# Fillers in SBUF that shift the buffers of a kernel for attention and two feed-forward layers to multiples of 2048 bytes

## The chip, the cores and the metric

The kernel runs on one core of a Trainium2 chip. The metric is the device time of one execution in microseconds (us); lower is better. Below, PE is TensorE's matmul, PEld its load of weights (the operand that stays in the array), DVE is VectorE, ACT is ScalarE, POOL is GpSimd, and SP is the engine that issues all transfers.

## What is computed

An attention of 12480 tokens (128 features) over 32 inducing points in two stages, and then two feed-forward layers of 128 by 2048 by 128:

```
h   = mab(I, x)                       # softmax over 12480 tokens
x   = mab(x, h)                       # softmax over 32 rows
h1  = x @ w_in1;  x = max(0.01 * h1, h1) @ w_out1
h2  = x @ w_in2;  y = (h2 * sigmoid(1.702 * h2)) @ w_out2
```

All inputs and outputs are float32. The two layers are nearly all of the arithmetic.

## The kernel before

**Tiling.** The tokens are worked on in 25 chunks of 512 (four quarters of 128 rows; the last chunk has 192). A chunk passes 16 tiles of 128 hidden features in each layer. Numbers are split into a high and a low part in the type fp32r, so that each product takes three matmuls: high weights by low data, low weights by high data, high by high. Every matmul of the main loop takes 128 by 128 weights and streams a moving tile of 128 partitions by 512 columns of 4 bytes, that is 2048 bytes in each partition.

**Main loop.** `iteration(i, half)` writes 16 steps `p` for each engine. One step on TensorE is, in this order, ten matmuls, each with its own load of weights:

- L554, L555, L556: the way out of layer 1. They stream `relu_lo`, `relu_hi`, `relu_hi` against `w_out1_hi`, `w_out1_lo`, `w_out1_hi`.
- L572: the way into layer 1 (folded with the attention). It streams `a_stack` against `g_stack`.
- L602, L603, L604: the way out of layer 2. They stream `gelu_lo`, `gelu_hi`, `gelu_hi` against `w_out2_hi`, `w_out2_lo`, `w_out2_hi`.
- L625, L626, L627: the way into layer 2. They stream `y_lo`, `y_hi`, `y_hi` against `w_in2_hi`, `w_in2_lo`, `w_in2_hi`.

Once a chunk one more matmul (L560, `a_stack` against `d_stack`) and four transposes (L531, 128 columns each, which prepare the next chunk) stand between the steps. The layers run one chunk apart, so the loop begins with a stretch in which only layer 1 is at work, and ends with one in which only layer 2 is. In each step ACT makes `relu_hi` (L703), `gelu` (L722) and `gelu_hi` (L723) from PSUM, and DVE makes `relu_lo` (L837) and `gelu_lo` (L868). `relu_*` and `gelu_*` have four slots of 2048 bytes, used in turn; `y_*` and `a_stack` have two. The weights of tile `f` begin 512 bytes times `f` behind the start of their buffer.

**Before the loop.** SP loads `x` twice (`x_blk` in blocks of tokens, part of `x_t` transposed) and then the weights, in one queue; TensorE turns the rest of `x` and does the first attention stage as the blocks land.

**Places in SBUF.** `sb(name, shape, dtype)` gives out addresses in the order of the calls, one buffer behind the other. In each partition, before the change, the buffers that TensorE reads in the main loop begin here (bytes, and the rest on division by 2048):

| buffers | first begins at | rest by 2048 |
|---|---|---|
| `w_out1_hi`, `w_out1_lo`, `g_stack`, `d_stack` | 16512 | 128 |
| `gelu_hi`, `gelu_lo`, `y_hi`, `y_lo` (in the room of `x_t`, which is used before them) | 119584 (`x_t`) | 800 |
| `w_in2_hi`, `w_in2_lo`, `w_out2_hi`, `w_out2_lo`, `relu_hi`, `relu_lo`, `a_stack` (in the room of `x_blk`) | 169504 (`x_blk`) | 1568 |

The order of the work is written out by hand; no scheduler moves it.

Of the kernel before, what the change touches and what calls it, by code (L numbers as in the profile page):

```python
# [30 lines left out]
def attention_moe_kernel(nc, x_transposed, x_blocks, inducing_transposed, w_in1, w_in1_blocks,  # L31
                         w_out1, w_in2, w_out2, out_chunks):
    fp32 = mybir.dt.float32
# [9 lines left out]
    N = x_transposed.shape[1]  # L43
# [29 lines left out]
    ctx = ExitStack()  # L73
    with ctx:
        def sb(name, shape, dtype, stack=ctx):
            return stack.enter_context(nc.sbuf_tensor(name, shape, dtype))
# [2 lines left out]
            return ctx.enter_context(nc.semaphore(name))  # L79


        w_out1_hi = sb("w_out1_hi", [128, HIDDEN], fp32r)
        w_out1_lo = sb("w_out1_lo", [128, HIDDEN], fp32r)
        g_stack = sb("g_stack", [128, HIDDEN], fp32r)
# [30 lines left out]
        pack = sb("pack", [BLOCK, QUARTERS, 4, M], fp32)  # L115


        early = ExitStack()
        x_t = sb("x_t", [128, N], fp32, early)
        x_blk = sb("x_blk", [BLOCK1, BLOCKS1 * QUARTERS * C], fp32, early)  # L120
# [7 lines left out]
        y_lo = sb("y_lo", [128, 2, TOK], fp32r)  # L128
        out_sb = sb("out_sb", [128, 2, TOK], fp32)
        sb("rest_of_x_t", [128, N - (3 * DEPTH + 7) * TOK], fp32)  # L130

        w_in2_hi = sb("w_in2_hi", [128, HIDDEN], fp32r)
        w_in2_lo = sb("w_in2_lo", [128, HIDDEN], fp32r)
# [783 lines left out]
```

How the kernel before makes its waits and increments, by code:

```python
        @block.sync  # L306
# [11 lines left out]
                    cols = tokens(GROUPS1[g])  # L318
                    sp.dma_start(x_t_q[:, :, cols], x_t_dram[:, :, cols]).then_inc(x_t_loaded[g], 16)
            sp.dma_start(w_out1_sb[:, :], w_out1).then_inc(w_out1_loaded, 16)
            sp.dma_start(w_in1_blk[:, :], w_in1_blocks).then_inc(w_in1_blk_loaded, 16)
            sp.dma_start(w_in1_sb[:, :], w_in1).then_inc(w_in1_loaded, 16)
            sp.dma_start(w_in2_sb[:, :], w_in2).then_inc(w_in2_loaded, 16)
            sp.dma_start(w_out2_sb[:, :], w_out2).then_inc(w_out2_loaded, 16)
            for t in range(CHUNKS):
                sp.wait_ge(out_copied, t + 1)
                held = out_sb[:, t % 2, 0:chunk_tokens(t)].rearrange("c (q r) -> c q r", q=QUARTERS)
                for first, end in stores(t):
                    b = first // BLOCK1
                    block_out = out_chunks[b, :, :].rearrange("c (q r) -> c q r", q=QUARTERS)
                    sp.dma_start(block_out[:, :, first - b * BLOCK1:end - b * BLOCK1],
                                 held[:, :, first - t * BLOCK:end - t * BLOCK]).then_inc(out_stored[t % 2], 16)
            for half in range(2):
                sp.wait_ge(out_stored[half], 16 * sum(len(stores(t)) for t in range(half, CHUNKS, 2)))
# [1 line left out]
        @block.gpsimd  # L338
# [13 lines left out]
            nc.gpsimd.memset(minus_hi[:, :], 0.0).then_inc(const_steps, 1)
            pool.wait_ge(const_steps, 3 + QUARTERS)
            nc.gpsimd.memset(minus_hi[M:2 * M, :], -1.0)
```

## Time and profile before

| | us |
|---|---|
| median of 3 runs | 995.94 |
| lowest and highest | 995.73, 996.66 |
| the profiled execution, its own time | 997.15 |
| its span, first to last instruction | 995.0 |
| PE busy | 974.9 |
| ACT, DVE, POOL busy | 674.2, 621.6, 30.7 |

The profile is of one execution. Its span is 2.15 us shorter than its own time; what lies around the span is the launch and the end. PE is counted as busy from the start of a matmul to a modelled end, which lies beyond the start of the next matmul. What a matmul costs in a stream is therefore read from one start to the next, called spacing below, and not from the duration that a row gives.

### The profile page before, as it was taken

How to read it: one execution, taken by the hardware profiler on the slowest of the kernel's cores; microseconds unless marked ns; L12 is line 12 of the kernel's file. 1: busy time of each engine (PE TensorE's matmuls, PEld its weight loads, DVE VectorE, ACT ScalarE, POOL GpSimd, SP SyncE). 2: the span in 40 equal slices, each digit the busy share in tenths (PEclk: the TensorE clock that was granted, in tenths of full speed). 3: DMA queues.
4: the chain of work that ended last, by engine and by line, in shares of the span. 5: the costliest groups of instructions: out<-in, count | busy, mean ns of one | idle time of the engine just before them, and what ended most of it. 6: DMA issues, size and time to landing. Idle time of an engine off the chain costs nothing.

```text
span 995.0 us, 13754 instructions
## 1 busy us (share of the span) xinstructions
PE 974.9 (98%) x4651; PEld 786.8 (79%) x4651; DVE 621.6 (62%) x1136; ACT 674.2 (68%) x1314; POOL 30.7 (3%) x42
## 2 busy tenths in 40 slices
PE   7798999999999999999999999999999999999998
PEld 4556888888888888888888888888888888888887
DVE  2278666666666666666666666666666675675654
ACT  3356777676676776766766766767767667667676
POOL 0092000000000000000000000000000000000000
PEclk9799999999999999999999999999999999999999
DMA  9900000000000000000000000000000000000000
GB/s 206 304 1 1 1 11 1 11 11 1 11 11 0 11 11 0 11 11 0 11 11 0 11 11 0 11 11 0 11 11 0 11 11 0 11 11 1 12 11 15
DMA packets 31924, 19.36 MB, mean 19 GB/s; under 512 B 26307, under 2 KB 30659, under 8 KB 30779
## 3 DMA queue, kind: packets, MB, share of 16 engines
q1 hardware_dynamic: 31899, 19.03, 7.5%
q8 instruction: 16, 0.26, 0.1%
q14 instruction: 9, 0.07, 0.0%
HBM read 12.63 MB, written 6.39 MB: 19 GB/s over the span
## 4 chain that ended last, share of the span: by engine, by line
PE 93%; DMA 3%; DVE 2%; SPq 1%; issue 0%; ACT 0%; DVEq 0%
PE ps L556 9%; PE ps L602 9%; PE ps L627 9%; PE ps L555 9%; PE ps L604 9%; PE ps L603 9%; PE ps L626 9%; PE ps L625 9%; PE ps L554 9%; PE ps L572 9%; DMA x_blk<-x_blocks 3%; PE ps L531 1%; DVE relu_lo L837 1%; PE ps L560 1%; SPq L313 1%; PE ps L432 0%
## 5 line engine op out<-in xcount | busy, mean ns | idle before, releaser
L868 DVE TENSOR_TENSOR gelu_lo<-gelu,gelu_hi 128x512 fp32r<-128x512 f32 (+1 forms) x400 | 271.3, 678 | 314.2 <-ACT gelu_hi L723 311.7
L722 ACT ACTIVATE gelu<-ps 128x512 f32<-128x512 f32 (+1 forms) x400 | 236.0, 590 | 262.1 <-PE ps L627 260.6
L837 DVE SCALAR_TENSOR_TENSOR relu_lo<-ps,relu_hi 128x512 fp32r<-128x512 f32 (+1 forms) x400 | 268.2, 671 | 10.1 <-ACT relu_hi L703 10.1
L703 ACT ACTIVATE relu_hi<-ps 128x512 fp32r<-128x512 f32 (+1 forms) x400 | 237.6, 594 | 9.6 <-PE ps L572 7.7
L723 ACT ACTIVATE gelu_hi<-ps 128x512 fp32r<-128x512 f32 (+1 forms) x400 | 232.8, 582 | 0.0
L554 PE MATMUL ps<-relu_lo,w_out_hi 128*128 128x512 f32 (+1 forms) x400 | 157.7, 394 | 2.7 <-DVE relu_lo L837 2.7
L556 PE MATMUL ps<-relu_hi,w_out_hi 128*128 128x512 f32 (+1 forms) x400 | 157.7, 394 | 0.0
L555 PE MATMUL ps<-relu_hi,w_out_lo 128*128 128x512 f32 (+1 forms) x400 | 155.8, 389 | 0.0
L572 PE MATMUL ps<-a_stack,g_stack 128*128 128x512 f32 (+1 forms) x400 | 155.6, 389 | 0.0
L602 PE MATMUL ps<-gelu_lo,w_out_hi 128*128 128x512 f32 (+1 forms) x399 | 154.7, 388 | 0.0
L627 PE MATMUL ps<-y_hi,w_in_hi 128*128 128x512 f32 (+1 forms) x400 | 154.6, 387 | 0.0
L604 PE MATMUL ps<-gelu_hi,w_out_hi 128*128 128x512 f32 (+1 forms) x400 | 154.0, 385 | 0.0
L603 PE MATMUL ps<-gelu_hi,w_out_lo 128*128 128x512 f32 (+1 forms) x400 | 153.9, 385 | 0.0
L626 PE MATMUL ps<-y_hi,w_in_lo 128*128 128x512 f32 (+1 forms) x400 | 153.9, 385 | 0.0
L625 PE MATMUL ps<-y_lo,w_in_hi 128*128 128x512 f32 (+1 forms) x400 | 153.9, 385 | 0.0
L554 PEld LDWEIGHTS ps<-relu_lo,w_out_hi 128*128 128x128 f32 x400 | 75.1, 188 | 20.7 <-DVE relu_lo L837 6.1
L572 PEld LDWEIGHTS ps<-a_stack,g_stack 128*128 128x128 f32 x400 | 75.1, 188 | 18.4 <-DVE g_stack L787 0.8
L602 PEld LDWEIGHTS ps<-gelu_lo,w_out_hi 128*128 128x128 f32 x399 | 75.2, 188 | 18.0 <-DVE gelu_lo L868 0.2
L603 PEld LDWEIGHTS ps<-gelu_hi,w_out_lo 128*128 128x128 f32 x400 | 75.2, 188 | 16.0
L556 PEld LDWEIGHTS ps<-relu_hi,w_out_hi 128*128 128x128 f32 x400 | 74.9, 187 | 16.3
L604 PEld LDWEIGHTS ps<-gelu_hi,w_out_hi 128*128 128x128 f32 x400 | 75.2, 188 | 15.5
L625 PEld LDWEIGHTS ps<-y_lo,w_in_hi 128*128 128x128 f32 x400 | 75.1, 188 | 15.5
(95 smaller groups left out, 576.0 us busy)
## 6 DMA issues: line engine op xcount, KB each, us to landing
x_blk<-x_blocks SPq DMA_DIRECT2D x4, 960.0 KB, 15.9
w_out_sb<-w_out SPq DMA_DIRECT2D x2, 1024.0 KB, 28.9
w_in_sb<-w_in SPq DMA_DIRECT2D x2, 1024.0 KB, 30.2
x_blk<-x_blocks SPq DMA_DIRECT2D x8, 240.0 KB, 5.8
w_in_blk<-w_in_blocks SPq DMA_DIRECT2D x1, 1024.0 KB, 31.6
x_t<-x_transposed SPq DMA_DIRECT2D x1, 960.0 KB, 23.0
out_chunks<-out_sb SPq DMA_DIRECT2D x3, 240.0 KB, 2.7
out_chunks<-out_sb SPq DMA_DIRECT2D x3, 224.0 KB, 2.6
```

What stands on the lines that cost most here:

```text
L554: nc.tensor.matmul(y, w_tile(w_out1_hi, f), relu_lo[:, f % DEPTH, 0:n], start=(f == 0), stop=False)
L555: nc.tensor.matmul(y, w_tile(w_out1_lo, f), relu_hi[:, f % DEPTH, 0:n], start=False, stop=False)
L556: last = nc.tensor.matmul(y, w_tile(w_out1_hi, f), relu_hi[:, f % DEPTH, 0:n], start=False, stop=False)
L572: nc.tensor.matmul(ps[:, h1_bank(i, p), 0:n], w_tile(g_stack, p), a_stack[:, half, 0:n], start=True, stop=True).then_inc(h1_ready, 1)
L602: nc.tensor.matmul(out, w_tile(w_out2_hi, f), gelu_lo[:, f % DEPTH, 0:n], start=(f == 0), stop=False)
L603: nc.tensor.matmul(out, w_tile(w_out2_lo, f), gelu_hi[:, f % DEPTH, 0:n], start=False, stop=False)
L604: last = nc.tensor.matmul(out, w_tile(w_out2_hi, f), gelu_hi[:, f % DEPTH, 0:n], start=False, stop=(f == TILES - 1 and not hi_first))
L625: nc.tensor.matmul(h2, w_tile(w_in2_hi, f), y_lo[:, y_half, 0:n], start=True, stop=False)
L626: nc.tensor.matmul(h2, w_tile(w_in2_lo, f), y_hi[:, y_half, 0:n], start=False, stop=False)
L627: nc.tensor.matmul(h2, w_tile(w_in2_hi, f), y_hi[:, y_half, 0:n], start=False, stop=True).then_inc(h2_ready, 1)
L837: nc.vector.scalar_tensor_tensor(out=relu_lo[:, p % DEPTH, 0:n], in0=ps[:, h1_bank(i, p), 0:n], scalar=0.0, in1=relu_hi[:, p % DEPTH, 0:n] ...
L868: nc.vector.tensor_tensor(gelu_lo[:, f % DEPTH, 0:n], gelu[:, f % DEPTH, 0:n], gelu_hi[:, f % DEPTH, 0:n].bitcast(fp32), ALU.subtract).the ...
```

## The change

A helper `align` takes a buffer that nothing reads or writes, large enough to bring the next buffer to a multiple of `HOME` = 2048 bytes. It stands at three places: ahead of `w_out1_hi` (1920 bytes), ahead of `x_t` (1376 bytes), and ahead of `w_in2_hi` (1280 bytes). After it all buffers of the table above begin at a multiple of 2048. `x_blk` begins at 172800 in place of 169504, since it stands behind `x_t` without a filler. The weights as loaded (`w_in1_sb` and the like) and the small buffers between `d_stack` and `pack` shift by 1920 bytes. No instruction is added, taken out or moved on any engine.

```diff
+        def align(name, used, stack=ctx):
+            sb(name, [128, (-used % HOME) // 4], fp32, stack)
+        HOME = 2048
+        align("to_home0", 16512)
         w_out1_hi = sb("w_out1_hi", [128, HIDDEN], fp32r)
...
         pack = sb("pack", [BLOCK, QUARTERS, 4, M], fp32)
+        align("to_home1", 121504)
         early = ExitStack()
         x_t = sb("x_t", [128, N], fp32, early)
...
         sb("rest_of_x_t", [128, N - (3 * DEPTH + 7) * TOK], fp32)
+        align("to_home2", 4 * N)
         w_in2_hi = sb("w_in2_hi", [128, HIDDEN], fp32r)
```

## Rows read from the trace of the kernel before

**Rows 1.** The page: busy time; granted clock and data rate by slices; chain.

```profile
PE 974.9 (98%) x4651; PEld 786.8 (79%) x4651; DVE 621.6 (62%) x1136; ACT 674.2 (68%) x1314; POOL 30.7 (3%) x42
...
PEclk9799999999999999999999999999999999999999
...
GB/s 206 304 1 1 1 11 1 11 11 1 11 11 0 11 11 0 11 11 0 11 11 0 11 11 0 11 11 0 11 11 0 11 11 0 11 11 1 12 11 15
...
PE 93%; DMA 3%; DVE 2%; SPq 1%; issue 0%; ACT 0%; DVEq 0%
```

**Rows 2.** Stretches of one chunk: length, busy time of PE, PEld, DVE, ACT, POOL; clock.

```profile
146.92:184.31 37.39, 37.39 (x167) 30.60 (x166) 23.98 (x44) 26.29 (x50) 0.00 (x0) 1.00 0.04 8
...
907.60:945.00 37.40, 37.40 (x167) 30.37 (x166) 23.28 (x43) 25.64 (x52) 0.00 (x0) 1.00 0.03 8
```

**Rows 3.** Matmuls by line, 499.80 to 519.95 us: count; busy us, mean ns; idle.

```profile
L556 PE MATMUL ps<-relu_hi,w_out_hi 128*128 128x512 f32 x9 | 3.6, 400 | 0.0
L555 PE MATMUL ps<-relu_hi,w_out_lo 128*128 128x512 f32 x9 | 3.5, 394 | 0.0
L572 PE MATMUL ps<-a_stack,g_stack 128*128 128x512 f32 x9 | 3.5, 394 | 0.0
L554 PE MATMUL ps<-relu_lo,w_out_hi 128*128 128x512 f32 x9 | 3.5, 392 | 0.0
L627 PE MATMUL ps<-y_hi,w_in_hi 128*128 128x512 f32 x9 | 3.5, 391 | 0.0
L625 PE MATMUL ps<-y_lo,w_in_hi 128*128 128x512 f32 x9 | 3.5, 389 | 0.0
L626 PE MATMUL ps<-y_hi,w_in_lo 128*128 128x512 f32 x9 | 3.5, 389 | 0.0
L602 PE MATMUL ps<-gelu_lo,w_out_hi 128*128 128x512 f32 x9 | 3.5, 389 | 0.0
L603 PE MATMUL ps<-gelu_hi,w_out_lo 128*128 128x512 f32 x9 | 3.5, 389 | 0.0
L604 PE MATMUL ps<-gelu_hi,w_out_hi 128*128 128x512 f32 x9 | 3.5, 389 | 0.0
```

**Rows 4.** L555 alone there: duration min/median/max, first and last start.

```profile
L555 PE MATMUL ps<-relu_hi,w_out_lo x9: 394/394/394, 500.4 to 518.8; 128*128 128x512 f32 x9
```

**Rows 5.** Instructions in order of time, two L554 eight steps apart: start, duration.

```profile
500.21 0.39 PE L554 MATMUL ps<-relu_lo,w_out_hi 128*128 128x512 f32 x1
...
518.56 0.39 PE L554 MATMUL ps<-relu_lo,w_out_hi 128*128 128x512 f32 x1
```

**Rows 6.** By line, 95.6 to 98.7 us, where other engines stand at other places.

```profile
L572 PE MATMUL ps<-a_stack,g_stack 128*128 128x512 f32 x3 | 1.2, 394 | 0.0
L556 PE MATMUL ps<-relu_hi,w_out_hi 128*128 128x512 f32 x2 | 0.8, 400 | 0.0
...
L627 PE MATMUL ps<-y_hi,w_in_hi 128*128 128x512 f32 x2 | 0.8, 391 | 0.0
```

**Rows 7.** In order of time: where ACT stands when L556 starts, twice.

```profile
96.66 0.57 ACT L703 ACTIVATE relu_hi<-ps 128x512 fp32r<-128x512 f32 x1
96.71 0.40 PE L556 MATMUL ps<-relu_hi,w_out_hi 128*128 128x512 f32 x1
...
500.41 0.60 ACT L722 ACTIVATE gelu<-ps 128x512 f32<-128x512 f32 x1 [0.72 <-PE ps L627]
...
500.68 0.40 PE L556 MATMUL ps<-relu_hi,w_out_hi 128*128 128x512 f32 x1
```

**Rows 8.** In order of time, layer 1 alone: two matmuls eleven apart.

```profile
86.22 0.39 PE L554 MATMUL ps<-relu_lo,w_out_hi 128*128 128x512 f32 x1
...
88.80 0.40 PE L572 MATMUL ps<-a_stack,g_stack 128*128 128x512 f32 x1
```

**Rows 9.** In order of time, layer 2 alone: two matmuls fourteen apart.

```profile
975.75 0.39 PE L602 MATMUL ps<-gelu_lo,w_out_hi 128*128 128x512 f32 x1
...
978.92 0.39 PE L604 MATMUL ps<-gelu_hi,w_out_hi 128*128 128x512 f32 x1
```

**Rows 10.** The chain of waits, 10 to 62 us: start, us, what.

```profile
9.78 26.80 DMA x_blk<-x_blocks
```

## The prediction

> **What bounds the kernel now.** I read the page first. PE is busy for 98% of the span, and the chain of work that ended last lies on PE for 93% of it [rows 1]. The other engines wait for TensorE: in one chunk of the main loop, 37.39 us, DVE works for 23.98 and ACT for 26.29 [rows 2]. The granted clock is 1.00 there, which is the upper of TensorE's two levels, 2.4 GHz. So the time is the number of matmuls times their spacing, and the change can only pay through the spacing, since it alters no instruction.
>
> The second view is the list of matmuls by line over nine steps in the middle of the loop [rows 3]. The ten lines of a step stream the same shape, and yet their durations differ: 392, 394, 400 and 394 ns in L554, L555, L556 and L572, but 389 in the other six, save L627 with 391. A duration contains a modelled tail. Eight steps take 518.56 - 500.21 = 18.35 us [rows 5], so a step of ten takes 2294 ns. The ten durations add up to 3921, so the tail is (3921 - 2294) / 10 = 163 ns, and the spacings are about 229, 231, 237 and 231 for the first four lines (I call them class A) and 226 to 228 for the other six (class B). At 2.4 GHz, 512 columns at one a cycle take 213.3 ns. Every matmul thus loses some 13 ns to something, and class A 2 to 11 ns more.
>
> The third look was for what this loss hangs on. It does not hang on what ACT and DVE are doing: near 96 us ACT stands elsewhere against TensorE (L556 starts as ACT goes from L723 to L703, and at 500.68 while ACT is in L722 [rows 7]), and the durations are the same to the nanosecond, 394, 400 and 391 [rows 3, 6]. It does not hang on the slot or on the tile of weights: L555 shows 394/394/394 over nine steps [rows 4], in which the moving tile takes all four slots and the weights nine places 512 bytes apart, some across a multiple of 2048. It goes with the class: with layer 1 alone, eleven matmuls take 88.80 - 86.22 = 2.58 us, 234.5 ns each [rows 8]; with layer 2 alone, fourteen take 978.92 - 975.75 = 3.17 us, 226.4 ns each [rows 9]. The classes do the same arithmetic in the same way. What differs is where their operands lie.
>
> **The change part by part.** Class A streams tiles that begin 1568 past a multiple of 2048 against weights that begin 128 past one; class B streams from 800 against weights at 1568. Steps of 512 do not count, by L555, so only rests by 512 or less can matter: class A has the moving tile at 32 and weights at 128, class B 288 and 32. The distance from weights to moving tile is 1440 in class A, which is not a multiple of 64, and 768 in class B, counted the other way, which is a multiple of 256. The change brings all to 0, a distance of 0: on any scale from 64 to 256 bytes that is class B's case. So I take it that a matmul whose two operands begin at the same place of such a line runs at class B's spacing, and that all ten will.
>
> The mixed pairs fit roughly. While L627 streams, the weights of L554, which lie in class A's place, are being loaded, and it takes 2 ns more than its class. L572 streams a class A tile while class B's weights are loaded, and still has 394: so the moving tile or its own weights count for more than the next weights.
>
> The sum: if all ten lines show 389, a step loses 3 + 5 + 11 + 5 + 2 = 26 ns. The steps in which both layers are at work run from about 98.6 to 945 us; at 37.4 us a chunk of 16 steps [rows 2], that is 22.6 chunks or 362 steps, and 362 x 26 ns = 9.4 us. To this come the layer-1 stretch (some 34 matmuls at 8 ns, 0.3 us) and L560 (22 of them at about 10 ns, 0.2 us): 9.9 us in all. The four transposes and L560 between the steps cost 37.39 - 16 x 2.294 = 0.69 us a chunk and are left as they are; they read `pack` and `ident`, whose shift by 1920 is a multiple of 64. All of it lies on the path, since nothing else is late: a step would take 2268 ns, while ACT needs 26.29 / 16 = 1.64 us of it and DVE 1.50 [rows 2]. In the last chunk's stretch, from 945 us on, I count nothing.
>
> The other engines read and write the same buffers. Their durations can change by the place too, but they have over a quarter of each step free, and TensorE would not wait. I cost that at nothing; the cover is 0.65 us a step.
>
> The loads of `x` also get another place: `x_blk` from 1568 past a multiple of 2048 to 768 (from 32 to 0 past a multiple of 64), `x_t` from 800 to 0. They are on the chain for 26.80 us at the start [rows 10], at 206 GB/s in the first slice of the span, against 304 in the second, in which mostly weights land, whose buffers already begin at a multiple of 64 [rows 1]. If the place were the reason, the load could shrink to 26.80 x 206 / 304 = 18.2 us, a gain of up to 8.6 us, less what TensorE's own work then holds back. No row excludes a loss of some tenths. `x_blk` also has 120 rows where the weights have 128, and other packets, so the rows do not show that the place is to blame. I take 0 and keep the gain for the low end.
>
> The profiled execution took 997.15 us, 1.21 above the median of 995.94 and 2.15 above its own span of 995.0. Against the profile the sum is 997.15 - 9.9 = 987.2; against the median 995.94 - 9.9 = 986.0, which I forecast. A part of the effect alone (L556 and L627 going to 389, the other three keeping half) would be 18 to 19 ns a step, near 989; so the forecast's own range is 984 to 991.
>
> **The rivals.**
>
> 1. *No change.* The classes differ in more than the rest by 512: class A's weights lie at 16 to 41 KB, far from its moving tiles at 202 KB and above, class B's operands lie within 50 to 85 KB of each other, and the change leaves that as it is. If distance or region makes the class, the time stays at 995.9. For it speaks that L572 keeps 394 although the weights loaded under it lie near. Against it speaks that nothing else in the trace shows a cost of distance. The Trainium skill points the same way: in "SBUF — State Buffer", section "Who interferes with whom", TensorE has two read ports of its own, one for the moving operand and one for weights, and waits on nobody; by that rule no address changes a spacing, and the sum is 0. The trace shows spacings of 226 to 237 for one shape at one clock, which that rule alone does not explain.
>
> 2. *Far more.* If the 13 ns that every matmul loses also come from tiles that begin in the middle of a line, all ten lines gain. The end of it is 213.3 ns: a step of 2133, 161 ns less, 58 us in all, 937 us. Halfway, at 220 ns, a step loses 94 ns, 34 us in all, 962. For it speaks that no operand of class B begins at a multiple of 64 now; against it, that the weights of class A do, and class A is the slower. The Trainium skill, in "TensorE: Matmul & The Clock Gate", section "Back-to-back issue gap", gives 512 columns about 216 ns when warm; an estimate by that page is 362 x 134 ns = 48 us less, near 947. No row here shows a matmul of 512 columns at that spacing.
>
> 3. *Slower.* The place of each operand by itself decides, or a distance of exactly 0 is the bad one: both streams of TensorE, the moving tile and the next weights, then begin at the same place and meet. Class A's weights already begin at a multiple of 64 and class A is slow; after the change all do. If all ten ran as layer 1 alone does, at 234.5 ns, a step would take 2345, 51 ns more, 18.5 us in all, 1014. This wins as soon as the mean of the ten spacings exceeds 229.4. Against it speaks that L555 passes all distances in steps of 512 without a trace of it.
>
> 4. *Only the loads gain.* The spacings stay and the 26.80 us shrink by some us: 988 to 995. It cannot be told from the forecast by time, only by the spacing.
>
> **How the numbers follow.** A measurement of this kernel can tell about 0.2%, 2 us, from no change. The forecast with its own range gets 0.50, no change 0.20, far more 0.12, slower 0.15, the loads alone 0.03. Faster by over 0.2% is 0.50 + 0.12 + 0.03 = 0.65, the same 0.20, slower 0.15. The range leaves out the slower case and the deepest part of "far more", and holds the rest: from 960, just below its halfway point, to 998, the upper end of no change. That leaves out 0.15 and some 0.04.
>
> **What would show it.** Right: the list by line shows 389 in all ten lines over nine steps, a step takes 2.27 us and a chunk 36.97, with DVE and ACT busy as before. Wrong at the class: L554, L555, L556 and L572 still show 392 to 400. Far more: the six lines of class B fall below 389 as well. Slower: they rise towards 397. The loads: the first item of the chain ends earlier than at 36.6 us.

## The result, and the profile after

The changed kernel takes 984.52 us (983.97 to 984.97, 4 runs) against 995.91 us (995.73 to 996.66, 4 runs): a ratio of 0.9883, 95% interval 0.9871 to 0.9895, 11.4 us less. The forecast was 986.0. The profiled execution took 983.97 us with a span of 981.9, so profile against profile the gain is 13.1 us of span.

The page of the changed kernel, busy time and chain, against [rows 1]:

```profile
PE 960.5 (98%) x4651; PEld 784.8 (80%) x4651; DVE 620.7 (63%) x1136; ACT 674.2 (69%) x1314; POOL 30.5 (3%) x42
...
PE 94%; DMA 3%; DVE 2%; SPq 1%; issue 0%; ACT 0%; DVEq 0%
```

The engines do the same work, and TensorE bounds the kernel as before. The matmuls by line, over nine steps in the middle of the loop (490 to 510.4 us; the numbers behind the first bar are busy us and mean ns), answer to [rows 3]. Line numbers are 8 higher: L562, L563, L564 and L580 are the lines of layer 1 that I called class A.

```profile
L633 PE MATMUL ps<-y_lo,w_in_hi 128*128 128x512 f32 x10 | 3.9, 389 | 0.0
L634 PE MATMUL ps<-y_hi,w_in_lo 128*128 128x512 f32 x10 | 3.9, 389 | 0.0
L635 PE MATMUL ps<-y_hi,w_in_hi 128*128 128x512 f32 x9 | 3.5, 389 | 0.0
L562 PE MATMUL ps<-relu_lo,w_out_hi 128*128 128x512 f32 x9 | 3.5, 389 | 0.0
L563 PE MATMUL ps<-relu_hi,w_out_lo 128*128 128x512 f32 x9 | 3.5, 389 | 0.0
L564 PE MATMUL ps<-relu_hi,w_out_hi 128*128 128x512 f32 x9 | 3.5, 389 | 0.0
L580 PE MATMUL ps<-a_stack,g_stack 128*128 128x512 f32 x9 | 3.5, 389 | 0.0
...
L612 PE MATMUL ps<-gelu_hi,w_out_hi 128*128 128x512 f32 x9 | 3.5, 389 | 0.0
```

All ten lines show 389 ns (L610 and L611 too), where layer 1 had 392, 394, 400 and 394 before. Two stretches of one chunk (length, then busy time by engine) answer to [rows 2]: 36.97 us against 37.39, with ACT and DVE busy as before.

```profile
143.41:180.38 36.97, 36.97 (x167) 30.61 (x166) 23.95 (x44) 26.30 (x50) 0.00 (x0) 1.00 0.03 8
882.67:919.63 36.96, 36.96 (x166) 30.47 (x164) 23.91 (x44) 26.30 (x50) 0.00 (x0) 1.00 0.03 8
```

Layer 1 alone, in order of time, answers to [rows 8]: eleven matmuls in 2.50 us, 227 ns each, where it was 234.5.

```profile
84.62 0.39 PE L562 MATMUL ps<-relu_lo,w_out_hi 128*128 128x512 f32 x1
...
87.12 0.39 PE L580 MATMUL ps<-a_stack,g_stack 128*128 128x512 f32 x1
```

The chain's first long item answers to [rows 10]: it ends at 8.65 + 26.54 = 35.19 us, not at 36.58.

```profile
8.65 26.54 DMA x_blk<-x_blocks
```

The span divides in three at two starts of the list in order of time, that of the first four transposes (L531 before) and that of the last matmul on `d_stack` (L560). Before and after:

```profile
61.65 0.33 PE L531 MATMUL ps<-ident,pack 128*128 128x128 f32 x1 [1.43 <-DVE pack L820]
...
974.22 0.28 PE L560 MATMUL ps<-a_stack,d_stack 128*128 128x192 f32 x1
```

```profile
59.18 0.33 PE L539 MATMUL ps<-ident,pack 128*128 128x128 f32 x1 [1.35 <-DVE pack L828]
...
961.14 0.27 PE L568 MATMUL ps<-a_stack,d_stack 128*128 128x192 f32 x1
```

What lies ahead of the first takes 59.18 us, it was 61.65; the loop between them takes 901.96, it was 912.57; the end takes 20.75, it was 20.77. So, profile against profile, 10.6 us came from the loop and 2.5 from what lies ahead of it.

### The profile page after: what moved, and what is told of

It is laid out like the page before. It is cut to its first block, busy times and chain, and to the rows that moved or that the text cites. A ratio compares the mean times of both kernels' runs of the same rounds, so it can differ in the third digit from the quotient of the medians.

```text
span 981.9 us, 13754 instructions
## 1 busy us (share of the span) xinstructions
PE 960.5 (98%) x4651; PEld 784.8 (80%) x4651; DVE 620.7 (63%) x1136; ACT 674.2 (69%) x1314; POOL 30.5 (3%) x42
## 4 chain that ended last, share of the span: by engine, by line
PE 94%; DMA 3%; DVE 2%; SPq 1%; issue 0%; ACT 0%; DVEq 0%
PE ps L610 9%; PE ps L611 9%; PE ps L612 9%; PE ps L635 9%; PE ps L634 9%; PE ps L633 9%; PE ps L562 9%; PE ps L564 9%; PE ps L563 9%; PE ps L580 9%; DMA x_blk<-x_blocks 3%; PE ps L539 1%; DVE relu_lo L845 1%; PE ps L568 1%; SPq L321 0%; PE ps L409 0%
## 5 line engine op out<-in xcount | busy, mean ns | idle before, releaser
L562 PE MATMUL ps<-relu_lo,w_out_hi 128*128 128x512 f32 (+1 forms) x400 | 156.5, 391 | 2.8 <-DVE relu_lo L845 2.8
L610 PE MATMUL ps<-gelu_lo,w_out_hi 128*128 128x512 f32 (+1 forms) x399 | 154.2, 386 | 0.0
L580 PE MATMUL ps<-a_stack,g_stack 128*128 128x512 f32 (+1 forms) x400 | 154.0, 385 | 0.0
L564 PE MATMUL ps<-relu_hi,w_out_hi 128*128 128x512 f32 (+1 forms) x400 | 154.0, 385 | 0.0
L611 PE MATMUL ps<-gelu_hi,w_out_lo 128*128 128x512 f32 (+1 forms) x400 | 153.9, 385 | 0.0
L612 PE MATMUL ps<-gelu_hi,w_out_hi 128*128 128x512 f32 (+1 forms) x400 | 153.9, 385 | 0.0
L563 PE MATMUL ps<-relu_hi,w_out_lo 128*128 128x512 f32 (+1 forms) x400 | 153.9, 385 | 0.0
L562 PEld LDWEIGHTS ps<-relu_lo,w_out_hi 128*128 128x128 f32 x400 | 75.1, 188 | 20.6 <-DVE relu_lo L845 6.1
L580 PEld LDWEIGHTS ps<-a_stack,g_stack 128*128 128x128 f32 x400 | 75.0, 188 | 15.9 <-DVE g_stack L795 0.8
L634 PEld LDWEIGHTS ps<-y_hi,w_in_lo 128*128 128x128 f32 x400 | 75.1, 188 | 15.2
L564 PEld LDWEIGHTS ps<-relu_hi,w_out_hi 128*128 128x128 f32 x400 | 75.1, 188 | 15.1
L612 PEld LDWEIGHTS ps<-gelu_hi,w_out_hi 128*128 128x128 f32 x400 | 75.1, 188 | 15.1
L635 PEld LDWEIGHTS ps<-y_hi,w_in_hi 128*128 128x128 f32 x400 | 75.1, 188 | 15.0
```

The source lines that it names most:

```text
L562: nc.tensor.matmul(y, w_tile(w_out1_hi, f), relu_lo[:, f % DEPTH, 0:n], start=(f == 0), stop=False)
L563: nc.tensor.matmul(y, w_tile(w_out1_lo, f), relu_hi[:, f % DEPTH, 0:n], start=False, stop=False)
L564: last = nc.tensor.matmul(y, w_tile(w_out1_hi, f), relu_hi[:, f % DEPTH, 0:n], start=False, stop=False)
L580: nc.tensor.matmul(ps[:, h1_bank(i, p), 0:n], w_tile(g_stack, p), a_stack[:, half, 0:n], start=True, stop=True).then_inc(h1_ready, 1)
L610: nc.tensor.matmul(out, w_tile(w_out2_hi, f), gelu_lo[:, f % DEPTH, 0:n], start=(f == 0), stop=False)
L611: nc.tensor.matmul(out, w_tile(w_out2_lo, f), gelu_hi[:, f % DEPTH, 0:n], start=False, stop=False)
```

## The experiments

The theory on record: a matmul runs at 226.7 ns if weights and moving tile begin at the same place of some line of 64 to 256 bytes, so their distance decides. The rivals: each operand's own place decides (a multiple of 64, or of the 2048 of the change), or the region of SBUF does. All kernels below compute the same in the same order; they differ in fillers alone (e10 in wider buffers of weights), and the times stand beside runs of the kernel before on the same chip, which took 996.3 to 996.8 us in these sessions.

### All operands 32 past a multiple of 64, and all at a multiple of 64

```diff
+        sb("fill0", [128, 8], fp32)
         w_out1_hi = sb("w_out1_hi", [128, HIDDEN], fp32r)
...
+        sb("fill1", [128, 8], fp32)
         early = ExitStack()
```

The first filler is in e1 alone, the second in both.

e1: 

> Two fillers of 32 bytes, ahead of w_out1_hi and of x_t, in the kernel before. Every operand of the main loop now begins 32 past a multiple of 64 and none at a multiple of 64 or 2048. If the distance between weights and moving tile decides (a multiple of 64), all ten lines show 389 ns and a chunk takes 36.96 us, as in the changed kernel: about 986, with the loads of x as slow as before (chain item of x_blk ending at 36.6 us). If each operand's own place at a multiple of 64 or of 2048 decides, nothing is gained: 392 to 400 in the layer 1 lines or worse, 995.9 or above.

e2: 

> One filler of 32 bytes, ahead of x_t, in the kernel before. Every operand of the main loop begins at a multiple of 64, none at a multiple of 2048 (rests 128, 832, 1600). If the distance by 64 decides, all ten lines show 389 ns and the time is that of the changed kernel, 984.5; x_t and x_blk too begin at a multiple of 64, so the loads gain as there. If the multiple of 2048 decides, the layer 1 lines keep 392 to 400 and the time stays above 993.

Both are slower than the kernel before: e1 1004.27 us, ratio 1.0083 (1.0057 to 1.0109); e2 1003.86 us, ratio 1.0083 (1.0058 to 1.0107). Lines of e1 (numbers 2 higher than before), 499.8 to 520 us, the layer 1 and the layer 2 line that lost most, and one of layer 2 whose duration is as before:

```profile
L558 PE MATMUL ps<-relu_hi,w_out_hi 128*128 128x512 f32 x9 | 3.6, 398 | 0.0
L606 PE MATMUL ps<-gelu_hi,w_out_hi 128*128 128x512 f32 x9 | 3.6, 397 | 0.0
...
L627 PE MATMUL ps<-y_lo,w_in_hi 128*128 128x512 f32 x9 | 3.5, 389 | 0.0
```

The same lines of e2 (numbers 1 higher), and two matmuls of its layer 2 alone, fourteen apart:

```profile
L557 PE MATMUL ps<-relu_hi,w_out_hi 128*128 128x512 f32 x9 | 3.6, 398 | 0.0
L605 PE MATMUL ps<-gelu_hi,w_out_hi 128*128 128x512 f32 x9 | 3.6, 397 | 0.0
...
L626 PE MATMUL ps<-y_lo,w_in_hi 128*128 128x512 f32 x9 | 3.5, 389 | 0.0
```

```profile
981.69 0.39 PE L603 MATMUL ps<-gelu_lo,w_out_hi 128*128 128x512 f32 x1
...
984.87 0.39 PE L605 MATMUL ps<-gelu_hi,w_out_hi 128*128 128x512 f32 x1
```

Three things follow. First, a distance that is a multiple of 64 is not enough: layer 1's is 1472 = 23 x 64 in both. Second, e1 and e2 agree with each other, by line and with loops of 920.62 and 920.64 us, although every operand lies 32 bytes further in e1. So each operand's own place does not matter, only distances do. Third, layer 2's distance is as before, -768, and alone it still runs at 3.18 / 14 = 227 ns; but among the matmuls of layer 1 it no longer does. In the kernel before it kept its speed there; why it did there and not here is not shown.

### Both layers put apart

```diff
+        sb("fill0", [128, 8], fp32)
         w_out1_hi = sb("w_out1_hi", [128, HIDDEN], fp32r)
...
-        align("to_home2", 4 * N)
+        align("to_home2", 4 * N + 32)
```

The first filler also moves all that stands behind it by 32, `x_t` among it.

> The changed kernel with 32 bytes more ahead of w_out1_hi and of x_t: in both layers weights and moving tile are 32 apart by 64 (layer 1: weights 32, tile 0; layer 2: weights 0, tile 32). If the distance decides, all ten lines run near the 234.5 ns that layer 1 alone took in the kernel before: some 397 ns by line, a step of 2.345 us, and 362 x 78 ns = 28 us over the changed kernel, near 1013, slower than the kernel before too. If weights at a multiple of 64 are what was slow, layer 1 shows 389 and layer 2 more. If region or distance in SBUF makes the classes, nothing moves from the changed kernel: 984.5.

It took 1009.94 us, ratio 1.0145 (1.0119 to 1.0172). The ten lines of e4 (numbers 9 higher than before) show 393 to 397 ns; one each of the way out of layer 2, the way out of layer 1 and the way into layer 2:

```profile
L613 PE MATMUL ps<-gelu_hi,w_out_hi 128*128 128x512 f32 x9 | 3.6, 397 | 0.0
L563 PE MATMUL ps<-relu_lo,w_out_hi 128*128 128x512 f32 x9 | 3.6, 397 | 0.0
...
L635 PE MATMUL ps<-y_hi,w_in_lo 128*128 128x512 f32 x9 | 3.6, 396 | 0.0
```

Layer 2 too is slow now, alone as well (233.3 ns). 32 bytes make 25 us against the changed kernel, with no operand moved to another region: this ends the region as a cause.

### The distance a multiple of 256, with no operand at a multiple of 64

```diff
+        sb("fill0", [128, 40], fp32)
         w_out1_hi = sb("w_out1_hi", [128, HIDDEN], fp32r)
...
+        sb("fill1", [128, 24], fp32)
         early = ExitStack()
```

> The kernel before with a filler of 160 bytes ahead of w_out1_hi and one of 96 ahead of x_t. Operands begin at 288, 1056 and 1824 past a multiple of 2048, all 32 past a multiple of 64; the distances from weights to moving tile are 1536 in layer 1 and -768 in layer 2, both multiples of 256. If a distance that is a multiple of 256 is all that is needed, all ten lines show 389 ns, a step takes 2.267 us and the time is that of the changed kernel, near 985. If the operands themselves must begin at a multiple of 2048 (or of 128 or 256), the time stays at or above 996.

It took 986.06 us, ratio 0.9894 (0.9877 to 0.991). A layer 1 line of e6, 300 to 318 us (duration min/median/max):

```profile
L556 PE MATMUL ps<-relu_lo,w_out_hi x8: 389/389/389, 301.8 to 317.9; 128*128 128x512 f32 x8
```

Its loop takes 901.94 us, that of the changed kernel 901.96. The multiple of 2048 is not needed, nor a multiple of 64 for any operand by itself. What it takes more, 1.5 us by the medians and 3.4 by the profiled executions, lies ahead of the loop (62.47 us against 59.18 in the profiles), of which below.

### The change without its first filler

```diff
-        align("to_home0", 16512)
...
-        align("to_home1", 121504)
+        align("to_home1", 119584)
```

> The changed kernel without its first filler: w_out1_hi, w_out1_lo, g_stack and d_stack begin at 128 past a multiple of 2048 again, all else at multiples of 2048. Layer 1's distance is -128. If multiples of 128 are enough, nothing changes: 389 ns in all ten lines, 984.5. If it takes a multiple of 256, layer 1 alone runs near 233 to 235 ns a matmul and the steps of both layers between 2.29 and 2.33 us: 994 to 1008. In both cases layer 2 alone runs at 226.7. The loads keep the places of the changed kernel: if x_blk at a multiple of 256 makes packets of 512 bytes faster, they take 29 ns here too, and 36 to 44 in e6_distance_256.

It took 998.48 us, ratio 1.0017 (1.0004 to 1.003). Lines of u0 (numbers 7 higher than before):

```profile
L561 PE MATMUL ps<-relu_lo,w_out_hi 128*128 128x512 f32 x9 | 3.6, 404 | 0.0
L634 PE MATMUL ps<-y_hi,w_in_hi 128*128 128x512 f32 x9 | 3.6, 396 | 0.0
...
L610 PE MATMUL ps<-gelu_hi,w_out_lo 128*128 128x512 f32 x9 | 3.5, 389 | 0.0
```

128 apart in layer 1 costs the whole gain of the loop and more: 917.95 us. Some 1.6 us of this are not the distance's. In this profile alone the granted clock falls to the lower of its two levels (1.2 GHz) inside the loop, in the stretch in which only layer 1 is at work (the last number but two is the clock); ahead of it TensorE was busy for 13.23 of 15.07 us at the upper level.

```profile
60.32:75.39 15.07, 13.23 (x82) 7.23 (x79) 14.57 (x25) 9.41 (x18) 14.43 (x16) 1.00 0.00 1
75.39:82.22 6.83, 6.66 (x25) 4.42 (x24) 6.04 (x12) 3.00 (x6) 1.29 (x1) 0.50 0.00 0
```

That stretch takes 31.92 us here, and 30.2 to 30.4 in the kernel before, e1, e2, e4, e5 and e9. Without these 1.6 us the loop would still be 3.8 us longer than before. So it takes a multiple of 256; the other two fillers without the first bring the loop nothing.

### Only `g_stack` apart

```diff
+        sb("fill0", [128, 8], fp32)
         g_stack = sb("g_stack", [128, HIDDEN], fp32r)
...
-        align("to_home1", 121504)
+        align("to_home1", 121504 + 32)
```

> The changed kernel with 32 bytes ahead of g_stack: of the ten weights of a step only those of the way into layer 1 (and d_stack) are 32 apart from the moving tile. If what counts is the tile that streams while the weights are being loaded, the matmul ahead of it (the third of the way out of layer 1) leaves 389 ns, since g_stack's weights are loaded under it. If it is the pair in one matmul, the way into layer 1 itself leaves 389. The others can follow, since a matmul that starts late shifts the next. A step takes 2.27 to 2.30 us, the time 985 to 997.

It took 991.36 us, ratio 0.9948 (0.9928 to 0.9968). Lines of e5 (numbers 9 higher), listed by busy time. In the order of the work L564 stands ahead of L565, the third of the way out of layer 1; L581, which uses `g_stack`, comes next, and then L611 and L612.

```profile
L565 PE MATMUL ps<-relu_hi,w_out_hi 128*128 128x512 f32 x9 | 3.6, 396 | 0.0
L612 PE MATMUL ps<-gelu_hi,w_out_lo 128*128 128x512 f32 x9 | 3.5, 393 | 0.0
...
L564 PE MATMUL ps<-relu_hi,w_out_lo 128*128 128x512 f32 x9 | 3.5, 389 | 0.0
...
L611 PE MATMUL ps<-gelu_lo,w_out_hi 128*128 128x512 f32 x8 | 3.2, 395 | 0.0
L581 PE MATMUL ps<-a_stack,g_stack 128*128 128x512 f32 x8 | 3.1, 390 | 0.0
```

In order of time:

```profile
503.49 0.40 PE L565 MATMUL ps<-relu_hi,w_out_hi 128*128 128x512 f32 x1
503.50 0.19 PEld L581 LDWEIGHTS ps<-a_stack,g_stack 128*128 128x128 f32 x1
503.73 0.39 PE L581 MATMUL ps<-a_stack,g_stack 128*128 128x512 f32 x1
```

The trouble begins one matmul ahead of the one that uses `g_stack`, in L565: while its tile streams, `g_stack`'s weights are loaded, and they are in place before L581 starts. L581 itself, whose own pair is 32 apart, shows 390. So the pair that counts is the streaming tile and the weights loaded under it. After one such pair it takes some matmuls until the spacing is back: from start to start 235, 228, 232.5, 231, then 227. Nearly the same row opens layer 1's stretch in the changed kernel, where no pair is apart: 236, 228, 233, 230, then 227. So this row is how a stream settles after a disturbance, and not the mark of a bad pair alone. One bad pair in ten costs 20 ns a step, and its loop takes 910.16 us.

### Other distances

```diff
-        w_out1_hi = sb("w_out1_hi", [128, HIDDEN], fp32r)
+        w_out1_hi = sb("w_out1_hi", [128, HIDDEN + 64], fp32r)[:, 4:HIDDEN + 4]
```

e9 uses fillers of 192 and 96 bytes as above. The line shown is e10's; it does so for all weights of layer 1, and with 2 in place of 4 for those of layer 2.

e9: 

> The changed kernel with 192 bytes more ahead of w_out1_hi and 96 ahead of x_t: the distance is -192, that is 64 by 256, in layer 1 and 96 in layer 2. It fills the table of distances: 0 gave 226.7 ns alone, 32, 160, 192 and 224 gave 233 to 234.3. If only 0 is good, both layers alone run at 233 to 235 ns and the time is near 1005 to 1010. If another distance spares more than 0 does, one of the layers alone runs below 226 ns.

e10: 

> The changed kernel with layer 1's weights 16 bytes and layer 2's weights 8 bytes behind a multiple of 256, the moving tiles at one. If distance has to be a multiple of 256 exactly, both layers alone run at 230 to 235 ns and the time is near 1000 to 1010. If distances below 32 (or below 16) bytes do not count, the layers (or layer 2) alone keep 226.7 and the time is near 985 (or near 996).

e9 took 1005.74 us, ratio 1.0092 (1.0072 to 1.0112), e10 998.19 us, ratio 1.002 (1.0008 to 1.0032). No distance spares more than 0 does, and even 8 bytes count. Layer 1 of e9, 64 apart, was expected at 233 to 235 ns alone and runs at 228.9. Lines of e10 (numbers 8 higher), the worst of layer 1, and one of layer 2:

```profile
L563 PE MATMUL ps<-relu_hi,w_out_lo 128*128 128x512 f32 x5 | 2.0, 398 | 0.0
...
L633 PE MATMUL ps<-y_lo,w_in_hi 128*128 128x512 f32 x5 | 2.0, 392 | 0.0
```

All stretches of one layer alone, by the rest of the distance (moving tile minus weights) by 256; the spacing is the mean over 12 to 21 starts of the list in order of time, behind the first few:

| distance by 256 | ns a matmul, alone | where |
|---|---|---|
| 0 | 226.7 | layer 2 before, e1, e2, u0; both layers after, e6 |
| 32 | 233.3 | layer 2 of e4 |
| 64 | 228.9 | layer 1 of e9 |
| 96 | 233.3 | layer 2 of e9 |
| 128 | 232.4 | layer 1 of u0 |
| 160 | 234.3 | layer 1 before |
| 192 | 233.3 to 233.5 | layer 1 of e1, e2 |
| 224 | 233.3 | layer 1 of e4 |
| 240 | 233.2 | layer 1 of e10 |
| 248 | 230.8 | layer 2 of e10 |

### The loads of `x`

```diff
         early = ExitStack()
+        sb("fill1", [128, 8], fp32, early)
         x_t = sb("x_t", [128, N], fp32, early)
```

e8: 

> The changed kernel with 32 bytes ahead of x_t in the early room alone: x_t and x_blk begin 32 past a multiple of 64 again, all operands of the main loop stay at multiples of 2048. If the place of x_t and x_blk made the loads faster, the chain item of x_blk ends near 36.6 us in place of 35.2, packets of 512 bytes take 39 ns in place of 29, and the time is 1 to 2.5 us above the changed kernel's. If the loads differed by chance, both are as in the changed kernel.

c1: 

> The changed kernel as it is, beside the next run, for the part of the gain that lies in the loads of x: in 4 to 8 us of the span some 270 to 280 GB/s land, the chain item of x_blk ends near 35 us, and the time is near 985.

c2: 

> The changed kernel with x_t and x_blk 32 past a multiple of 64 (x_blk 32 past one of 256), once more and beside the changed kernel. If the place of x_blk by 256 makes its first packets, of 512 bytes, faster: 204 to 240 GB/s in 4 to 8 us, the chain item of x_blk ends 1 to 2.5 us later than in c1_changed, and the time is 1 to 2.5 us above it. If not, both times are the same within 0.5 us.

e8 took 985.0 us, ratio 0.9888 (0.9866 to 0.9909); c1 984.18 us, ratio 0.9872 (0.9854 to 0.9889); c2, on c1's chip, 985.23 us, ratio 0.9889 (0.9872 to 0.9905). The intervals overlap, so the time alone does not tell them apart. The first 4 us of blocks landing do: the stretch 4 to 8 us of c1 and then of c2 (last number: GB/s), and the chain's item in each (start, length):

```profile
4.00:8.00 4.00, 3.22 (x14) 2.38 (x15) 0.69 (x2) 0.56 (x1) 0.00 (x0) 1.00 0.96 277
...
9.35 24.32 DMA x_blk<-x_blocks
```

```profile
4.00:8.00 4.00, 2.69 (x12) 2.07 (x12) 0.66 (x1) 0.56 (x1) 0.00 (x0) 1.00 1.01 231
...
9.83 24.96 DMA x_blk<-x_blocks
```

The loop takes 901.97 us in both. Over all kernels: where `x_blk` begins at a multiple of 256 (the changed kernel, c1, u0, e5, e10) 265 to 279 GB/s land in that stretch and the first transposes start at 57.6 to 59.2 us; where it begins 32, 64 or 96 past one (before, e1, e2, e4, e6, e8, e9, c2) it is 204 to 237 GB/s and 59.5 to 62.5 us. The two sets do not overlap, and the means of the starts lie 2.4 us apart. The packets of 512 bytes, of which the first blocks are made, take 28 to 30 ns in the mean of the first 12 us in the one set and 34 to 42 in the other, as was expected of a place that counts. `x_t` has the same rest by 256 as `x_blk` in every kernel, so which of the two counts is not told apart.

Not all of the 2.4 us is the loads'. The chain's item of `x_blk` ends at 33.67 to 35.19 us in the one set and at 34.79 to 37.47 in the other: 2.1 us apart in the mean, 1.4 between the kernel before and the changed one, 1.1 between c1 and c2; in e8 it ends at 36.47, where 36.6 was expected. From this end to the first transposes it takes 23.9 to 24.0 us in seven kernels and 24.5 to 25.2 in the other six (before, e1, e6, e8, c1, c2). In these six, by the traces' records of the clock, it is granted at its lower level, 1.2 GHz, for 4.8 to 6.2 us past the end of the load, in the seven for 3.2 to 3.8. It had fallen while TensorE waited for blocks (in the kernel before it was busy for 8.95 us of the stretch 22 to 36 us). The ten us behind the end of the load in c1, c2, the kernel before and the changed one, in this order, with the clock as the last number but two:

```profile
33.67:43.67 10.00, 9.96 (x108) 7.51 (x112) 2.75 (x6) 3.05 (x8) 0.00 (x0) 0.69 0.96 389
```

```profile
34.79:44.79 10.00, 9.96 (x113) 7.40 (x114) 2.77 (x7) 3.55 (x8) 0.00 (x0) 0.75 0.95 383
```

```profile
36.58:46.58 10.00, 9.95 (x112) 7.49 (x112) 2.76 (x6) 3.21 (x8) 0.00 (x0) 0.71 0.95 391
```

```profile
35.19:45.19 10.00, 9.95 (x124) 7.45 (x128) 3.38 (x9) 3.59 (x9) 0.00 (x0) 0.81 0.96 392
```

So c1, whose load ended 1.1 us ahead of c2's, started its transposes only 0.6 us ahead. And c1 and the changed kernel are one kernel: how long the clock stays low behind the load differs between two executions of it, and is not the change's doing. Of the 2.5 us between the profiles of the kernel before and the changed one, 1.4 are the load and 1.1 the clock.

## Why the prediction was right

**The bound.** That the time is the number of matmuls times their spacing held in every run: the loop follows the lines, and nothing else became late (u0's 1.6 us at the lower clock are the one exception seen).

**The sum for the loop.** 26 ns a step were forecast, 2294 - 2267 = 27 came, and the loop gave 10.6 us against 9.9. The chunk came out at the forecast length, 36.97 us. One slip in the sum changes nothing: the part of the effect that stands behind the upper half of the range is 11 + 2 + (3 + 5 + 5) / 2 = 19.5 ns a step, not 18 to 19, and still gives 989.

**The reason.** Of its steps one held, one was too wide and one was wrong. That the distance decides, and not the place, held (e1 against e2; e6). "On any scale from 64 to 256 bytes" was too wide: only 256 is right, and a distance that is a multiple of 64 alone made the kernel slower by 7 to 8 us (e2). The change has a distance of 0, which is a multiple on every scale, so the forecast was safe from this; that is luck as far as the scale goes. "The moving tile or its own weights count for more than the next weights" was wrong, by e5: the tile that streams and the next weights are the pair that counts. By this reading, L627's 391 in [rows 3] is the first bad pair of a step, since class A's weights are loaded under it, and L572's 394, with a good pair of its own, is the recovery from those ahead of it. What stays open is the size: the four bad pairs of a step of the kernel before, all 160 apart by 256, cost 2, 4, 5 and 11 ns, and recovery takes one matmul there and three in e5.

**The loads.** They were taken as 0 with a gain kept for the low end; this is the term that was mis-sized. The 2.5 us of the profiles are more than the change gave, by luck of the two executions that were profiled: the kernel before took 997.15 us there, above its median, the changed one 983.97, its lowest. By the medians 11.4 us came; less 10.6 for the loop, 0.8 is left for what lies ahead of it, if the loop takes the same in every execution (it took 901.94 to 901.97 us in the five profiles in which all distances are multiples of 256). So of the 1.5 us by which the result lies below the forecast, 0.7 are the loop's and 0.8 the loads'. c1 and c2, which differ in the loads alone, lie 1.05 us apart by their medians, after and e8 0.5, and neither pair is clear of the noise; the rate and the packets are. The row that tempted me, 206 GB/s against 304 in [rows 1], was mostly not the place: the mean of the first slice is 222 after the change. The Trainium skill says in "DMA: Bandwidth & Descriptors", section "How a descriptor splits into AXI transactions", that a transaction of at most 256 bytes must start at a multiple of 256, and that a descriptor which does not start there spends beats on bytes that it does not use. The traces agree in the direction and in the 256, here by the place in SBUF that is written. An estimate by that page for a packet of 512 bytes that begins 32 past is 17 beats in place of 16, 6%, while the rows show 231 against 277 GB/s, more than that.

**The rivals.** No change, by region, fell with e4, and the loads alone with the 389 ns of all ten lines. By the Trainium skill ("SBUF — State Buffer", section "Who interferes with whom") TensorE's two read ports wait on nobody; here places alone move the kernel from 984 to 1010 us, and the measurement decides. Far more did not come: class B's 389 ns stayed, and no distance in the table goes below 226.7. The slower case had its condition wrong for a distance of 0, but its price was near the mark for others: e4 pays 25 us over the changed kernel, 23.7 of them in the loop, where 28 were expected.

## What to carry to other kernels

In a stream of fp32r matmuls that TensorE alone bounds, lay out SBUF so that each tile that streams and the weights loaded under it are a multiple of 256 bytes apart; the cheapest way is to begin every such buffer at a multiple of 256. Compare the spacing of matmuls of one shape by line before assuming a spacing to be the floor, and work out the new distance of every pair before placing a filler: one that moves a bad distance to another bad one cost e2 7 to 8 us more and u0 2, while e5, with one bad pair of ten left, kept 5 of the 11 us.

## What the runs showed of the hardware

- The moving tile of TensorE and the weights loaded under it interact through their distance in SBUF: 226.7 ns a matmul (fp32r, 512 columns, clock 1.00) at a distance that is a multiple of 256 bytes, 229 to 234 at all others tried, down to 8 bytes apart.
- The cost is of the state of the stream, not of a matmul alone: after one bad pair the next three matmuls are off as well (235, 228, 232.5, 231, then 227), and pairs that are good by themselves stay slow among bad ones (e2: 397 ns in L605, 227 from start to start alone).
- What the other engines do at that time left no mark on it: [rows 6] show the durations of [rows 3] to the nanosecond with ACT at another place.
- Blocks of `x` landed at 265 to 279 GB/s where the buffers they go to begin at a multiple of 256 in SBUF, and at 204 to 237 elsewhere.
- Two executions of one kernel differ in how long the clock stays at 1.2 GHz behind a wait for loads: 3.7 us (the changed kernel) and 6.2 (c1), and the start of the loop with it.
- Not found: how the two reads of TensorE come to disturb each other, and what the remaining 13 ns over 213.3 are.
